# Attention in twelve units, interleaved with the first layer's steps on 256-token groups

## What was changed

The attention is cut into 12 units of one chunk and half the heads. Four run alone; each of the others is issued in every second step of the first layer, on every engine. The first layer runs on six groups of 256 tokens, so a projection is 16 matmuls of 256 columns with both products in one bank. The attention products are turned: the values and the state are the loaded weights, the probabilities and queries (128 columns) are streamed, and the result has the head's dimensions on the partitions, with the two batches at partitions 0 and 64. The result needs no transpose: it is stored into `x_parts` by small DMAs, 8 for a unit (the batch, the part and the piece of the head each have one). The divisor, now a row, goes through packed tiles and a DRAM scratch back to all partitions. The first layer's output is computed turned as well (8 products of 256 columns in place of 12 of 320 for twice the tokens). Raw weights are loaded straight into the half of their slot that their low part overwrites.

```diff
+
+
+SLOTS = UNITS + 2
+ALONE = 4
+
+
+def slot_at(n):
+
+    u = ALONE + n // 2
+    return u if n % 2 == 0 and u < SLOTS else None
+
...
+            def load_a(u):
+                c, half = divmod(u, 2)
+                src = a_scratch[c:c + 1, NU * half:NU * (half + 1)]
+                sp.dma_start(prob[:, u % 3], src.to_broadcast([P, NU, L])).then_inc(a_in[u % 3], 16)
+
...
             def load_raw(j):
-                if j >= 2:
-                    sp.wait_ge(w_ready, j - 1)
-                if j < NT1:
-                    sp.dma_start(raw[:, j % 2], w1_d[j]).then_inc(raw_in[j % 2], 16)
-                else:
-                    sp.dma_start(raw[:, j % 2, 0:W2C], w2_d[j - NT1]).then_inc(raw_in[j % 2], 16)
+                if j >= 4:
+                    sp.wait_ge(raw_in[j % 4], 16 * (j // 4))
+                src = w1_d[j] if j < NT1 else w2_d[j - NT1]
+                sp.dma_start(raw_slot(j), src).then_inc(raw_in[j % 4], 16)
+
+            def pack_n(u):
+                sp.wait_ge(take_done, u + 1)
+                for b in range(B):
+                    r = 64 * b + D
+                    sp.dma_start(ncp[16 * b:16 * (b + 1)], ysb[r:r + 1, u % 3]).then_inc(n_in, 16)
+
+            def store_r(u):
+                sp.wait_ge(rden_done, u + 1)
+                sp.dma_start(r_scratch[u], den[:]).then_inc(r_out, 16)
+
+            def spread_r(u):
+                sp.wait_ge(r_out, 16 * (u + 1))
+                if u > 0:
+                    sp.wait_ge(scale_done, u)
+                for b in range(B):
+                    src = r_scratch[u:u + 1, 16 * b:16 * (b + 1)].rearrange("a p (x t) -> a (p x t)", x=1)
+                    sp.dma_start(nbc[64 * b:64 * b + PAD].rearrange("p h t -> p (h t)"),
+                                 src.to_broadcast([PAD, HU * L])).then_inc(nbc_in, 16)
+
+            def store_x(u):
+
+                c, half = divmod(u, 2)
+                sp.wait_ge(xlo_done, u + 1)
+                for part, src in enumerate((xhi, xlo)):
+                    for b in range(B):
+                        cols = slice((B * c + b) * L, (B * c + b + 1) * L)
+                        if half == 0:
+                            parts = [(0, 32, xs[:, 3 * part, cols]), (32, D, xs[0:32, 1 + 3 * part, cols])]
+                        else:
+                            parts = [(0, 24, xs[32:P, 1 + 3 * part, cols]),
+                                     (24, D, xs[64 * part:64 * (part + 1), 2, cols])]
+                        for d0, d1, dst in parts:
+                            sp.dma_start(dst.bitcast(F32),
+                                         src[64 * b + d0:64 * b + d1].bitcast(F32)).then_inc(x_in[c], 16)
 
...
+            for u in range(SLOTS):
+                if 1 <= u <= UNITS:
+                    store_r(u - 1)
+                if u + 3 < UNITS:
+                    sp.wait_ge(s_done, u + 2)
+                    if u + 1 >= 2:
+                        sp.wait_ge(qs_done, u)
+                    load_qk(u + 3)
+                    if u >= 2:
+                        sp.wait_ge(dec_done, u - 1)
+                        load_ea(u + 3)
+                    sp.wait_ge(y_done, u + 1)
+                    load_a(u + 3)
+                    load_tok(u + 3)
+                if u < UNITS:
+                    pack_n(u)
+                if u in (3, 7):
+                    load_og((u + 1) // 4)
+                if 1 <= u <= UNITS:
+                    spread_r(u - 1)
+                if u >= 2:
+                    store_x(u - 2)
+                if u < ALONE:
+                    load_raw(u + 2)
+                elif 2 * u < NT1 + 2:
+                    load_raw(2 * u - 2)
+                    load_raw(2 * u - 1)
+
+            for j in range(NT2):
+                if j == 0:
+                    for c in range(NCH):
+                        sp.wait_ge(x_in[c], 2 * STORES * 16)
+                if j >= EXTRA:
+                    sp.wait_ge(p2_done, past(p2_done, NT1 * (NCH - 1) + j - EXTRA + 1))
+                load_raw(NT1 + j)
...
+                nc.gpsimd.tensor_tensor(low, raw_main, high.bitcast(F32), ALU.subtract).then_inc(w_ready, 1)
+
+            def mask(u):
+                pool.wait_ge(exp_done, u + 1)
+                nc.gpsimd.affine_select(out=prob[:, u % 3], in_=prob[:, u % 3], compare_op=ALU.is_ge, fill=0.0,
+                                        base=0, pattern=[[0, NU], [1, L]], channel_multiplier=-1).then_inc(mask_done, 1)
...
+            def slot(u):
+                if u + 1 < CARRY:
+                    k_decayed(u + 1)
+                if 2 <= u + 1 < UNITS:
+                    q_scaled(u + 1)
+                if u + 2 < UNITS:
+                    mask(u + 2)
...
+            mask(0)
+            mask(1)
+            for u in range(ALONE):
+                slot(u)
+                split(u)
+            for n in range(2 * (SLOTS - ALONE)):
+                if n + ALONE < NT1:
+                    split(n + ALONE)
+                u = slot_at(n)
+                if u is not None:
+                    slot(u)
+            for j in range(NT1, NT1 + NT2):
+                split(j)
...
+            def gate_sigmoid(pair):
+                act.wait_ge(og_in, 32 * (pair + 1))
+                nc.scalar.activation(og[0:YR], og[0:YR], ACT.Sigmoid).then_inc(sig_done, 1)
+
+            def weights(u):
+                c, half = divmod(u, 2)
+                act.wait_ge(per_step_ready, 1 if c == 0 else 2)
+                act.wait_ge(a_in[u % 3], 16 * (u // 3 + 1))
+                for n in range(NU):
+                    w = NU * half + n
+                    ins = nc.scalar.activation(prob[:, u % 3, n], prob[:, u % 3, n], ACT.Exp,
+                                               bias=per_step[:, c, 0, w:w + 1])
+                ins.then_inc(exp_done, 1)
+
+            def x_high(u):
+                act.wait_ge(scale_done, u + 1)
+                if u > 0:
+                    act.wait_ge(xlo_done, u)
+                    act.wait_ge(*stores_before(u - 1))
+                nc.scalar.activation(xhi[:], ysb[:, u % 3], ACT.Identity).then_inc(xhi_done, 1)
+
+            def slot(u):
+                if u + 2 < UNITS:
+                    weights(u + 2)
+                if u in (4, 8):
+                    gate_sigmoid(u // 4)
+                if u >= 2:
+                    x_high(u - 2)
+
+            gate_sigmoid(0)
+            weights(0)
             weights(1)
-            act.wait_ge(o_in, 16)
-            nc.scalar.activation(o_sig[:], o_sig[:], ACT.Sigmoid).then_inc(sig_done, 1)
-            weights(2)
-            weights(3)
-            weights(4)
-            for n in range(KC):
...
+            def take_y(u):
+                dve.wait_ge(y_done, u + 1)
+                dve.wait_ge(sig_done, u // 4 + 1)
+                nc.vector.tensor_tensor(ysb[:, u % 3], by_head(banks[0:YR, YB, :]), og[0:YR, u % 4],
+                                        ALU.mult).then_inc(take_done, 1)
+
+            def one_over_den(u):
+                dve.wait_ge(n_in, 32 * (u + 1))
+                if u > 0:
+                    dve.wait_ge(r_out, 16 * u)
+                nc.vector.tensor_scalar(den[:], ncp[:], -1.0, 1.0, ALU.mult, ALU.max).then_inc(neg_done, 1)
+                dve.wait_ge(neg_done, u + 1)
+                nc.vector.tensor_tensor(den[:], den[:], ncp[:], ALU.max).then_inc(den_done, 1)
+                dve.wait_ge(den_done, u + 1)
+                nc.vector.reciprocal(den[:], den[:]).then_inc(rden_done, 1)
+
+            def scale_y(u):
+                dve.wait_ge(nbc_in, 32 * (u + 1))
+                nc.vector.tensor_tensor(ysb[:, u % 3], ysb[:, u % 3], nbc[0:YR], ALU.mult).then_inc(scale_done, 1)
+
+            def x_low(u):
+                dve.wait_ge(xhi_done, u + 1)
+                if u > 0:
+                    dve.wait_ge(*stores_before(u - 1))
+                nc.vector.tensor_tensor(xlo[:], ysb[:, u % 3], xhi[:].bitcast(F32), ALU.subtract).then_inc(xlo_done, 1)
+
+            def slot(u):
+                if 1 <= u <= UNITS:
+                    one_over_den(u - 1)
+                if u < CARRY:
+                    next_state(u)
+                if u + 1 < UNITS:
+                    probs(u + 1)
+                if u >= 2:
+                    scale_y(u - 2)
+                if u < UNITS:
+                    take_y(u)
+                if u >= 2:
+                    x_low(u - 2)
+
             dve.wait_ge(turned, 2)
-            nc.vector.tensor_copy(per_step[:, 1:NCH], banks[:, GB, GROWS:NCH * GROWS].rearrange(
-                "p (c r) -> p c r", r=GROWS)).then_inc(per_step_ready, 1)
-            for c in range(NCH):
-                if c < NCH - 1:
...
-            def scores(c):
-                pe.wait_ge(qk_in[c % 2], 16 * (c // 2 + 1))
-                for half in range(2):
-                    if c > 0:
-                        pe.wait_ge(prob_done, UNITS * (c - 1) + 2 * half + 2)
-                    for x in range(HU):
+            def scores(u):
```

(143 more changed lines are left out.)

600 lines of the change are left out of this document (261 added, 339 removed).

## The program it belongs to

```python
for t in range(S):
    m_new = np.maximum(f_gate[:, :, t] + m, i_gate[:, :, t])
    f_stab = np.exp(f_gate[:, :, t] + m - m_new)
    i_stab = np.exp(i_gate[:, :, t] - m_new)
    m = m_new
    C = f_stab[:, :, None, None] * C + i_stab[:, :, None, None] * np.einsum('bhd,bhe->bhde', vt, kt)
    n = f_stab[:, :, None] * n + i_stab[:, :, None] * kt
    h_tilde = np.einsum('bhde,bhe->bhd', C, qt)
    nq = np.einsum('bhd,bhd->bh', n, qt)[:, :, None]
    o = 1.0 / (1.0 + np.exp(-o_gate[:, :, t]))
    y[:, :, t] = o * h_tilde / np.maximum(np.abs(nq), 1.0)
x = y.transpose(0, 2, 1, 3).reshape(B * S, H * D)
x = ((x @ w_a) * (x @ w_b)) @ w_out
h = x @ w_in
out = np.maximum(0.01 * h, h) @ w_out2
```

## The kernel as it stood

| | |
|---|---|
| median of 3 runs | 519.05 us |
| profiled execution: its own time, its span | 517.12 us, 515.4 us |
| TensorE matmul busy | 469.3 us (91%) |
| TensorE weight load busy | 424.1 us (82%) |
| VectorE, ScalarE, GpSimd busy | 178.0, 145.0, 119.2 us |
| chain that ended last, by engine | PE 85%, DMA 7%, DVE 4%, ACT 1% |
| granted TensorE clock | 1.0 throughout |

### One profiled run, no edit

One profiled execution on the slowest core, in us unless ns is written; L12 is line 12 of the kernel. 1 busy time (PEld: TensorE's weight loads), 2 busy tenths in 40 slices (PEclk: granted clock), 3 DMA queues, 4 the chain that ended last, 5 costly groups with the idle time before them and its releaser, 6 DMA issues.

```text
span 515.4 us, 6763 instructions
## 1 busy us (share of the span) xinstructions
PE 469.3 (91%) x2750; PEld 424.1 (82%) x2750; DVE 178.0 (35%) x304; ACT 145.0 (28%) x301; POOL 119.2 (23%) x86
## 2 busy tenths in 40 slices
PE   2545938987999999999999999999999999999997
PEld 2535938977988888888888888889899998999986
DVE  8332313262143522422322422353343433333333
ACT  1754340300031212311213212252233332332322
POOL 3245460740199800000000354450000000000000
PEclk9999999999999999999999999999999999999999
DMA  6999570830033400000000122200000100010001
GB/s 203 338 285 284 161 208 22 268 141 0 1 121 125 119 23 1 0 1 0 2 0 1 49 65 61 81 29 1 1 0 1 52 2 1 1 52 0 1 0 52
DMA packets 10895, 35.46 MB, mean 69 GB/s; under 512 B 1168, under 2 KB 2880, under 8 KB 10064
## 3 DMA queue, kind: packets, MB, share of 16 engines
q1 hardware_dynamic: 10864, 35.03, 22.0%
HBM read 32.96 MB, written 2.06 MB: 68 GB/s over the span
## 4 chain that ended last, share of the span: by engine, by line
PE 85%; DMA 7%; DVE 4%; ACT 1%; SPq 1%; issue 0%; DVEq 0%; ACTq 0%
PE banks L735 43%; PE banks L756 28%; PE banks L693 7%; PE banks L681 3%; DMA qk_buf<-qk 2%; DMA ea_scratch<-ea_rows 2%; PE banks L656 1%; DMA weights<-a_scratch 1%; PE banks L705 1%; DMA a_scratch<-a_cum 1%; ACT weights L375 1%; DVE o_scaled L550 1%; PE banks L769 1%; DVE a_dec L483 1%; PE banks L670 0%; DVE x_parts L515 0%
## 5 line engine op out<-in xcount | busy, mean ns | idle before, releaser
L405 ACT ACTIVATE a_copy<-banks 128x512 f32<-128x512 f32 x84 | 50.3, 599 | 286.6 <-PE banks L735 286.6
L735 PE MATMUL banks<-x_parts,w_slots_high 128*128 128x512 f32 x504 | 122.1, 391 | 0.0
L735 PEld LDWEIGHTS banks<-x_parts,w_slots_high 128*128 128x128 f32 x504 | 92.9, 188 | 17.4
L735 PE MATMUL banks<-x_parts,w_slots_low 128*128 128x512 f32 x360 | 88.7, 396 | 0.0
L735 PEld LDWEIGHTS banks<-x_parts,w_slots_low 128*128 128x128 f32 x360 | 67.3, 191 | 13.0
L756 PE MATMUL banks<-w_slots_high,hidden_high 128*128 128x320 f32 x336 | 74.5, 309 | 0.3 <-DVE hidden_low L594 0.3
L583 DVE TENSOR_TENSOR hidden<-banks,a_copy 128x512 f32<-128x512 f32 x36 | 24.9, 692 | 136.4 <-ACT a_copy L405 136.4
L586 DVE SCALAR_TENSOR_TENSOR hidden<-banks,a_copy 128x512 f32<-128x512 f32 x48 | 33.2, 691 | 107.6 <-ACT a_copy L405 107.6
L594 DVE TENSOR_TENSOR hidden_low<-hidden,hidden_high 128x512 fp32r<-128x512 f32 x84 | 62.0, 738 | 0.1
L756 PEld LDWEIGHTS banks<-w_slots_high,hidden_high 128*128 128x128 f32 x336 | 57.8, 188 | 3.7 <-DVE hidden_low L594 0.6
L756 PE MATMUL banks<-w_slots_low,hidden_high 128*128 128x320 f32 x240 | 53.1, 308 | 0.0
(11 more groups left out here) (74 smaller groups left out, 400.0 us busy)
## 6 DMA issues: line engine op xcount, KB each, us to landing
w_raw<-w SPq DMA_DIRECT2D x12, 544.0 KB, 4.6
weights<-a_scratch SPq DMA_DIRECT2D x12, 512.0 KB, 6.9
w_raw<-w SPq DMA_DIRECT2D x16, 352.0 KB, 2.8
qk_buf<-qk SPq DMA_DIRECT2D x6, 896.0 KB, 11.3
tok_buf<-tok SPq DMA_DIRECT2D x6, 656.0 KB, 5.0
ea_cols<-ea_scratch SPq DMA_DIRECT2D x10, 256.0 KB, 9.8
o_sigmoid<-og SPq DMA_DIRECT2D x1, 1920.0 KB, 10.4
out<-x SPq DMA_DIRECT2D x6, 320.0 KB, 2.4
```

Of the source, the lines that this page charges most:

```text
L405: act.activation(acp[:, j % 2], banks[:, 2 * (j % 2), :], ACT.Identity).then_inc(copy_done, 1)
L735: ins = nc.tensor.matmul(out, lhs, rhs, start=(n == 0), stop=(n == len(pairs) - 1))
```

## On the chip

The edit cost 4.0% of the run time.

The changed kernel took 539.01 us (median of four runs, 537.11 to 540.24) against 518.33 us of the kernel before on the same chip: 4.0% slower, ratio 1.0397 with an interval of [1.0351, 1.0442]. The forecast was 487 us. The profiled execution took 537.11 us, with a span of 535.3 us.

The account below looks back on a forecast made before the run. Bound by the attention's chain before the first layer, then by TensorE: 72 + 205 + 26 + 12 = 315 us to the second layer, its 171 us and 1 to 2 us for the rest gave 487 us, range 471 to 510.

Parts of the forecast that it names:

- The first projection at 72 us: Start of the first layer: four units alone at 8 to 10 us each, behind a start of 30 us.
- A step of the first layer at 2.85 us: First layer on TensorE: 24 products of 256 columns at 118 ns a step, 72 steps 205 us against 194.
- a unit's products at 3.2 us: Woven attention on TensorE: eight units add about 3.2 us of products each, 26 us.
- I allow 12 us of stalls: Woven first layer: 12 us lost to loads and the divisor's round trips through DRAM.
- GpSimd's 11 us in a slot: Woven slot: two splits, mask and scalings take GpSimd 11 us against TensorE's 9, with GpSimd four tiles ahead.
- Its 171 us stay: Second layer: starts at 315 us, 29 earlier, and its length of 171 us is unchanged.
- The slower side: Woven units stall on DMA latency, 10 us more in each of eight slots: near 535 us, chance of slower 0.05.

## Review

### Why the prediction was wrong

The forecast was 487 us, 6% faster than before; measured were 539 us, 4% slower. Of the 52 us between them, 38 are stalls beyond those allowed for and 7 a misread row; the rest are small differences. The steps, one by one:

**The first projection at 72 us: the time was right, by luck.** It started at 73.2 us in the profile, 64 us earlier than before. The sum had four units of 8 to 10 us behind a start at 30 us, and nothing for the stores. In the trace the four units' products ran from 25.2 us and were done at 52.8 us, and TensorE then stood idle for 20.45 us, until the stores of the second unit had been issued and had landed. Two errors cancelled.

**A step of the first layer at 2.85 us, a unit's products at 3.2 us: right.** Measured were 2.87 us (202.19 to 205.06 us) and 3.35 us at the full clock. The smaller token groups cost what was forecast: 72 steps of 2.87 us are 207 us, where the kernel before had 194 us. Behind the idle stretches a unit took 6.2 us instead, at half the clock.

**"I allow 12 us of stalls": this is the step that failed.** From the first projection to the second layer passed 283.6 us (73.2 to 356.9). 72 steps of 2.87 us and eight units of 3.35 us are 233.4 us, so 50 us were lost and not 12. After the first projection TensorE's waits up to 210 us add up to 34.0 us, 23.9 of them for GpSimd's scaled keys; the rest is, for the most part, products at half the clock behind those waits. The forecast weighed GpSimd's 11 us in a slot (two steps and a woven unit) against TensorE's 9, counted on GpSimd being four weight tiles ahead, and took 12 us for loads and round trips. The lead didn't help: TensorE never waited for a weight tile, but for scalings that GpSimd, working in order, does behind a split. And SyncE, which issues the transfers, isn't in the sum at all; no row of busy time shows its issuing. Yet the change adds 13 issues to each unit for the divisor and the result, eight of them stores at 0.74 us each, and a slot's list is 14 us long against 9 us of TensorE's work.

**The main cause: a ring of waits through SyncE's queue, 22 us.** The change puts 13 more transfers for each unit on one in-order queue, and the order of issue closed the slots into a ring: a weight tile's load stood behind the eight stores, GpSimd's split waited for the load, the next unit's scaled queries stood behind the split, and SyncE waited for these before its next loads. That made slots of 16, 22 and 20.5 us. It can be cut at either of two places: with only the loads moved to the slot's start the kernel took 516.6 us, with only GpSimd's order turned 518.5 us, with both 517.0 us: 22 us, once. Without the ring the change would have been level with the kernel before (518.3 us), not faster.

**The second part: the issue time itself, shown in its direction but not in its size.** With the ring cut, the kernel was still 30 us over the forecast. Cutting each store in two, same bytes, added 61 us (578.3 us), so the number of issues does set the pace. Giving half of the stores to ScalarE's queue took only 7.5 us off (509.5 us), and a fifth unit ahead of the layer another 4 us (505.6 us). A unit's stores also hold the next unit's result back, which has one buffer; that loop takes 8.9 us at the end of the attention, and whether it or SyncE's list of 12 to 14 us is the bound wasn't told apart.

**The low clock: in the woven part a consequence.** It stood at half from about 35 us until the first projection was done, and again behind each of the three gaps. With 17 us of repeated projections put into the gaps, the unit behind the first one ran at full clock (32 products in 1.10 us in place of 1.99), and the kernel still took 539.3 us. What the low clock ahead of the first projection costs wasn't tried; TensorE waited 20 us behind it anyway.

**"Its 171 us stay": wrong by a misread row.** The chain's row at 344.49 us with 16 products was taken for the first of the second layer. A step there has eight, and the first such row stands at 334.15 us. So the second layer, to the end, took 181 us before and 178.5 us after, and the sum was short by some 7 us. With that mended, the forecast would have been about 495 us, still faster.

**The slower side was named, with the wrong weight.** The text gave near 535 us if woven units stall on DMA latency, "since every engine takes its work in order", and gave slower a chance of 0.05. That work in order lets one late load hold everything was right. The latency of a transfer wasn't the reason: a raw weight load took 4.5 us in the median from issue to landing (3.7 to 5.7 us), as it did before (4.6 us). What came late was its issue. And the nearness of 535 to 539 us is partly luck: it was made of 80 us of stalls behind a first projection at 90 us, less what the stalls hide, where the trace has 50 us behind one at 73 us.

**What weaving itself brings.** With all units ahead of the layer the kernel took 562.7 us, so weaving gained 24 us as it stood. Against the old attention the new form loses: dense steps began at 180.8 us in place of 137.7 us. TensorE is busy for about 62 us with the attention's four kinds of products, over half of it at the lower clock, against 90 us before; what was added are the transfers for the divisor and for the result.

What stays open: with the ring cut, two store queues and five units ahead, there are still about 22 us between the first projection and the second layer that steps and units don't account for (75.6 to 327.2 us, less 72 steps of 2.87 us and seven units of 3.35 us). How they divide between issue on the two queues, VectorE's order and the clock wasn't tried. Nor was a form with fewer, larger stores, or a second buffer for the result's two parts.

### What to carry to other kernels

Count the transfers that a change adds, and price them at the queue's issue time, as the profile's timeline of the issuing engine shows it: here mostly 0.42 us for a load of 324 to 544 KB, and 0.56 to 0.89 us for a store of 16 to 64 KB. Then compare the sum of a stage with the compute engine's time in it, as one does for every other engine. When work of two pipelines is woven on in-order engines, follow each wait once around all queues; a prefetch belongs at the head of the slot, because behind a wait or a long list of stores it is no prefetch.

### What the runs showed of the hardware

An issue's cost hardly followed its size: eight stores of one unit took 6.0 us, sixteen of half the bytes 11.9 us, and a weight tile of 544 KB mostly 0.43 us (two of six took 1.15 and 1.24 us). An engine's "busy" row leaves the issuing out altogether; only the queue's timeline has it.

VectorE's subtraction with both operands in SBUF took 2.56 us beside a subtraction of GpSimd of 2.40 us that had begun 0.11 us earlier, and ended 0.27 us after it; away from GpSimd's work it takes 0.34 to 0.42 us. The Trainium skill's page "SBUF — State Buffer", section "SBUF: two separate sides", says that the port pair the two share is an exclusive lock, held for a whole instruction; the trace agrees with that. Cut into four pieces of 0.77 us, GpSimd's subtraction held VectorE less (812 ns mean against 1,232 ns), as such a lock would have it. VectorE's products of an operand in PSUM and one in SBUF had the same length with GpSimd's subtraction whole and in pieces (1,215 and 1,213 ns for the 1,024 columns of `weights`), and one that began beside a GpSimd subtraction took 1.22 us.

In the changed kernel the granted clock was at half (1.2 GHz) while TensorE was idle ahead of the first projection, still at half from 73 to 77 us, and full (2.4 GHz) from 81 to 95 us, after projections and a unit without a gap. Behind the idle time of 6.66 us it was at half again (101 to 107 us). The same 32 score products took 1.99 us at one level and 1.10 us at the other. The row of the clock has to be read with care: at 25 us these products took 1.98 us, the length of the lower level, while the row says 1.00; it shows half only from about 35 us on. In the version with only the loads moved it says 1.00 from 36 to 54 us too, where the same products took 1.98 us. So the length of a known product decides, not the row alone.
